# Weights loaded in place, a zero-padded first block, scaling two steps ahead, low products last

### What does this kernel compute?

```python
for t in range(S):                                   # S = 768
    state = alpha[:, :, t, :, None] * state + einsum('bhd,bhe->bhde', k[:, :, t], v[:, :, t])
    y[:, :, t] = einsum('bhd,bhde->bhe', q[:, :, t], state)
x = y.transpose(0, 2, 1, 3).reshape(3072, 384)
h = x @ w_in;  g = h * clip(h + 3, 0, 6) / 6;  x = g @ w_out       # first MLP
h = x @ w_in2; g = relu(h) ** 2;               out = g @ w_out2    # second MLP
```

### Which lines change?

- Weights are loaded straight into the place of their low part (`w_in_raw` lies where `w_in_lo` lies); the high part is copied out of it and the low part is made in place. No load of a first-MLP group waits for a split any more. Loads for the second MLP wait until the last use of the group in the first.
- The first block reads values that were padded with zeros on the host, so that the output falls in the rows of `x_parts` at once: 12 output matmuls for a tile in place of 8, and no `tails` DMAs for these four tiles. All its inputs have places of their own, and tiles 4 and 5 load without waiting.
- Range checks of the first four tiles move behind step 0; the first states are copied by ScalarE, not VectorE; GpSimd makes the low parts of the first two weight groups behind its four `scale`s.
- `scale` moves from one step ahead of the scores to two, `make_decays` from two steps to three.
- `hidden` and `project` issue their products by kind and not by tile of rows; `project` starts when the high part is there, and waits for the low part before its last three products.
- Inputs of the tile after next are loaded ahead of a tile's `tails` moves, except for a block's last tile. Low weight parts are made one step later than high ones.

```diff
-W2_AT = {FG * (n // 2 + 1) + 2 * (n % 2): n for n in range(len(W_ORDER))}
-W_STAGES = 2
+DECAYS_LEAD = 3
+SCALE_LEAD = 2
+W2_AT = {FG * (n // 2 + 1) + 2 * (n % 2) + 2: n for n in range(len(W_ORDER))}
...
-        w_in_lo = sb("w_in_lo", [P, KT, FF], F32R)
+        w_in_raw, w_in_lo = sb_after("w_in_lo", [P, KT, FF], "w_in_raw", [P, KT, FF])
-        w_out_lo = sb("w_out_lo", [P, FT, DM], F32R)
+        w_out_raw, w_out_lo = sb_after("w_out_lo", [P, FT, DM], "w_out_raw", [P, FT, DM])
-        x_parts = sb("x_parts", [P, 2, 2, KT, BLK], F32R)
+        first_v, x_parts = sb_after("x_parts", [P, 2, 2, KT, BLK], "first_v", [P, 2, BATCH, PAD_W])
...
             def load_w(n):
...
                 if n < len(W_ORDER):
-                    if n >= W_STAGES:
-                        sp.wait_ge(w_hi_split, n - W_STAGES + 1)
-                        sp.wait_ge(w_lo_split, n - W_STAGES + 1)
+                    src = w_in1 if kind == "in" else w_out1
...
+                    used = STEPS - FT + FG * (g + 1)
+                    if kind == "in":
+                        sp.wait_ge(h_made, used)
                     else:
+                        sp.wait_ge(g_free, 2 + used)
...
-            for t in range(BATCH):
-                move_tails(t)
-            load_w(2)
-            for t in (4, 5):
+            for t in range(BATCH):
                 load_decays(t)
                 load_keys(t)
                 load_values(t)
+                if t >= 2:
+                    load_w(t - 2)
...
...
             for t in range(BATCH):
                 scale(t)
-                if t == 1:
-                    split_w(0)
+            split_w(0)
             split_w(1)
             for g in range(2 * STEPS):
                 low(g)
-                if g < STEPS:
-                    for t in tiles_at(g, -1):
-                        scale(t)
+                for t in tiles_at(g, -SCALE_LEAD):
+                    scale(t)
...
                 if g == 0:
-                    check_ranges(3)
+                    for t in range(BATCH):
+                        check_ranges(t)
...
-                    for t in tiles_at(g, -2):
-                        make_decays(t)
-                    for t in tiles_at(g, 0):
-                        decay_state(t)
-                        mask(t)
+                for t in tiles_at(g, -DECAYS_LEAD):
+                    make_decays(t)
+                for t in tiles_at(g, 0):
+                    decay_state(t)
+                    mask(t)
...
+            def attend_first(t):
+                bank_y = banks(t)[0]
                 wait_loaded(pe, v_loaded, t)
                 pe.wait_ge(masked, 2 * (t + 1))
+                for m in range(KT):
+                    for kind, j in enumerate((m, TAIL)):
+                        for half in range(2):
+                            last = nc.tensor.matmul(bank_y[HALF * half:HALF * (half + 1), m * TILE:(m + 1) * TILE],
+                                                    first_values(t)[:, kind, m, half, :], masked_t[:, half, j, :],
+                                                    start=kind == 0, stop=kind == 1)
+                last.then_inc(y_made, 1)
...
             def hidden(g):
...
-                for m in range(KT):
-                    for i, (w, part) in enumerate(((w_in_hi, 0), (w_in_hi, 1), (w_in_lo, 0))):
+                for i, (w, part) in enumerate(((w_in_hi, 0), (w_in_hi, 1), (w_in_lo, 0))):
...
+                    for m in range(KT):
...
             def project(g):
                 n, f = divmod(g, FT)
-                pe.wait_ge(g_lo, g + 1)
+                pe.wait_ge(g_hi, g + 1)
...
+                if f < FT - 1:
+                    for m in range(KT):
+                        product(m, w_out_hi, 0)
+                    for m in range(KT):
+                        product(m, w_out_lo, 0)
+                    pe.wait_ge(g_lo, g + 1)
+                    for m in range(KT):
+                        last = product(m, w_out_hi, 1)
...
-            score(0)
-            score(1)
-            attend(0)
-            add_up(0)
...
+            for t in range(BATCH):
+                score(t)
+                turn_keys(t)
+                attend_first(t)
+                add_up(t)
```

More of the change, by code:

```diff
@@ L36 @@
 KQ_W = 2 * PAIRS * TILE
-IN_W = ALPHA_W + KQ_W + DM
+ATT_W = ALPHA_W + KQ_W
+IN_W = ATT_W + DM
+PAD_W = 2 * KT * P
 RANGE_MAX = 1e30
@@ L79, in sb, with sb_after @@
             return ctx.enter_context(nc.sbuf_tensor(name, shape, dt))
+        def sb_after(name, shape, before, before_shape):
+            with nc.sbuf_tensor(before, before_shape, F32) as first:
+                pass
+            return first, sb(name, shape, F32R)
         def pb(name):
@@ L119, in slot @@
         def slot(t):
-            s = slot_of(t)
-            return inputs[:, s, :] if s < 2 else x_flat[:, (s - 2) * IN_W:(s - 1) * IN_W]
+            return x_flat[:, t * ATT_W:(t + 1) * ATT_W] if t < BATCH else inputs[:, t % 2, :]
         def pairs(ap):
@@ L143, in values, with first_values @@
         def values(t):
-            return slot(t)[:, ALPHA_W + KQ_W:IN_W]
+            return inputs[:, t % 2, ATT_W:IN_W]
+        def first_values(t):
+            return first_v[:, 1, t, :].rearrange("p (a b c d) -> p a b c d", a=2, b=KT, c=2)
         def banks(t):
@@ L157, in half_rows @@
             return slice(HALF * half, HALF * half + HD)
+        W_RAW, W_HI, W_LO = range(3)
         def w_slot(n, part):
@@ L161, in w_slot @@
             if kind == "in":
[L162 to L172, removed]
+                return (w_in_raw, w_in_hi, w_in_lo)[part][:, :, g * FG * P:(g + 1) * FG * P]
+            return (w_out_raw, w_out_hi, w_out_lo)[part][:, g * FG:(g + 1) * FG, :]
         init_pool = sem("init_pool")
@@ L176, in chunked_program @@
         act_warm = sem("act_warm")
[L177 to L180, removed]
+        a_loaded = [sem(f"a_loaded{i}") for i in range(BATCH + 2)]
+        kq_loaded = [sem(f"kq_loaded{i}") for i in range(BATCH + 2)]
+        v_loaded = [sem(f"v_loaded{i}") for i in range(BATCH + 2)]
+        w_loaded = [sem(f"w_loaded{i}") for i in range(len(W_ORDER))]
         w_hi_split = sem("w_hi_split")
@@ L224, in wait_w_loaded @@
             k, m = divmod(n, len(W_ORDER))
-            engine.wait_ge(w_loaded[W_STAGES * k + m % W_STAGES], 16 * (m // W_STAGES + 1))
+            engine.wait_ge(w_loaded[m], 16 * (k + 1))
         def tiles_at(g, after):
-            n, f = divmod(g, FT)
-            return [BATCH * (n + 1) + c for c in range(BATCH) if n < NBLK - 1 and f - after == SCORE_AT[c]]
+            scored_in = [(n * FT + SCORE_AT[c], BATCH * (n + 1) + c) for n in range(NBLK - 1) for c in range(BATCH)]
+            return [t for at, t in scored_in if max(at + after, 0) == g]
         block = ctx.enter_context(nc.Block())
@@ L246, in load_values @@
             def load_values(t):
-                if t > 3 and prior_of(t) < TILES - BATCH:
-                    sp.wait_ge(u_made, prior_of(t) + 1)
-                sp.dma_start(values(t), v_in[t, :, :]).then_inc(v_loaded[slot_of(t)], 16)
+                if t < BATCH:
+                    sp.dma_start(first_v[:, 1, t, :], v_first[t, :, :]).then_inc(v_loaded[slot_of(t)], 16)
+                    return
+                if BATCH + 2 <= t < TILES - BATCH + 2:
+                    sp.wait_ge(u_made, t - 1)
@@ L301, in _ @@
                 load_values(t)
-            load_w(3)
+                if t >= 2:
+                    load_w(t - 2)
+            load_decays(4)
+            load_keys(4)
+            load_values(4)
+            load_w(2)
+            load_w(3)
+            load_decays(5)
+            load_keys(5)
+            load_values(5)
+            for n in range(4, len(W_ORDER)):
+                load_w(n)
             for t in range(BATCH, TILES):
[L304 to L307, removed]
+                if t % BATCH == BATCH - 1:
+                    move_tails(t)
                 if t + 2 < TILES:
@@ L311, in _ @@
                     load_values(t + 2)
+                if t % BATCH < BATCH - 1:
+                    move_tails(t)
             for n in range(len(W_ORDER), 2 * len(W_ORDER)):
@@ L428, in _ @@
             act.wait_ge(act_warm, 1)
[L429 to L441, removed]
+            for t in range(BATCH):
+                copy_keys(t)
+                x_high(t)
+                first_state(t)
+                if t in (1, 2):
+                    split_w(t - 1)
             for g in range(2 * STEPS + LAG):
@@ L594, in _ @@
                     evacuate(n - 1)
[L595 to L604 removed]
+                for t in tiles_at(g, -DECAYS_LEAD):
+                    make_decays(t)
+                for t in tiles_at(g, 0):
+                    decay_state(t)
+                    mask(t)
+                for t in tiles_at(g, 1):
+                    x_low(t)
+                    if t < TILES - BATCH:
+                        update_state(t)
                 for m, at in W1_AT.items():
[L606 removed]
```

(92 more changed lines are left out.)

179 lines of the change are left out of this document (75 added, 104 removed).

### What did one profiled run look like?

One profiled execution on the slowest core, in us unless ns is written; L12 is line 12 of the kernel. 1 busy time (PEld: TensorE's weight loads), 2 busy tenths in 40 slices (PEclk: granted clock), 3 DMA queues, 4 the chain that ended last, 5 costly groups with the idle time before them and its releaser, 6 DMA issues.

```text
span 943.6 us, 12633 instructions
## 1 busy us (share of the span) xinstructions
PE 893.6 (95%) x4946; PEld 736.6 (78%) x4946; DVE 351.1 (37%) x506; ACT 335.6 (36%) x596; POOL 315.0 (33%) x250
## 2 busy tenths in 40 slices
PE   4579879999999999999999999999999999999997
PEld 3468768878788887877788888888888888888886
DVE  7476435553553465255314332121121221221111
ACT  3245233332433334243335452342333333332322
POOL 6233314332433334243332333333332333323332
PEclk9689989999999999999999999999999999999999
DMA  8243420231122113203012200000000000000000
GB/s 257 67 147 93 126 84 6 58 99 52 48 57 57 48 54 102 54 21 84 15 62 71 97 34 1 1 34 1 13 22 1 34 1 0 34 1 1 34 1 34
DMA packets 21467, 47.30 MB, mean 50 GB/s; under 512 B 4000, under 2 KB 11680, under 8 KB 21408
## 3 DMA queue, kind: packets, MB, share of 16 engines
q1 hardware_dynamic: 21408, 46.50, 16.7%
HBM read 39.41 MB, written 4.72 MB: 47 GB/s over the span
## 4 chain that ended last, share of the span: by engine, by line
PE 88%; DVE 3%; issue 3%; DMA 2%; POOL 1%; SPq 1%; ACT 1%; POOLq 0%; DVEq 0%; ACTq 0%
PE h_ps L685 41%; PE o_ps L699 39%; PE att_ps L630 3%; PE att_ps L652 2%; PE att_ps L656 2%; PE att_ps L638 1%; DMA x_mid<-w_out 1%; DMA x_mid<-w_in 1%; SPq L278 1%; DVE x_mid L476 1%; PE att_ps L666 1%; DMA inputs<-att_in 1%; DVE masked_t L499 1%; POOL g_parts L340 0%; DVE h_act L527 0%
## 5 line engine op out<-in xcount | busy, mean ns | idle before, releaser
L340 POOL TENSOR_TENSOR g_parts<-h_act,g_parts 128x512 fp32r<-128x512 f32 x192 | 249.2, 1298 | 599.0 <-ACT g_parts L396 598.8
L685 PE MATMUL h_ps<-x_parts,w_in_hi 128*128 128x512 f32 x1152 | 362.9, 396 | 6.3 <-DMA x_parts<-tails 6.3
L699 PE MATMUL o_ps<-g_parts,w_out_hi 128*128 128x512 f32 x1152 | 354.9, 389 | 0.3 <-POOL g_parts L340 0.2
L685 PEld LDWEIGHTS h_ps<-x_parts,w_in_hi 128*128 128x128 f32 x1152 | 215.1, 190 | 51.3 <-issue 7.1
L699 PEld LDWEIGHTS o_ps<-g_parts,w_out_hi 128*128 128x128 f32 x1152 | 216.1, 188 | 45.9 <-POOL g_parts L340 1.1
L396 ACT ACTIVATE g_parts<-h_act 128x512 fp32r<-128x512 f32 x192 | 121.3, 632 | 292.6 <-PE o_ps L699 248.7
L685 PE MATMUL h_ps<-x_parts,w_in_lo 128*128 128x512 f32 x576 | 225.3, 391 | 0.0
L699 PE MATMUL o_ps<-g_parts,w_out_lo 128*128 128x512 f32 x576 | 224.0, 389 | 0.0
L530 DVE SCALAR_TENSOR_TENSOR h_act<-h_ps,h_gate 128x512 f32<-128x512 f32 x96 | 66.3, 691 | 288.5 <-ACT h_gate L391 288.5
L527 DVE SCALAR_TENSOR_TENSOR h_act<-h_gate,h_ps 128x512 f32<-128x512 f32 x96 | 65.7, 685 | 190.5 <-ACT h_gate L388 190.4
L685 PEld LDWEIGHTS h_ps<-x_parts,w_in_lo 128*128 128x128 f32 x576 | 109.2, 190 | 23.5
(11 more groups left out here) (97 smaller groups left out, 393.3 us busy)
## 6 DMA issues: line engine op xcount, KB each, us to landing
inputs<-att_in SPq DMA_DIRECT2D x22, 451.5 KB, 4.4
inputs<-att_in SPq DMA_DIRECT2D x22, 448.0 KB, 5.4
result<-inputs SPq DMA_DIRECT2D x18, 256.0 KB, 2.4
inputs<-v_in SPq DMA_DIRECT2D x22, 192.0 KB, 5.3
x_mid<-w_in SPq DMA_DIRECT2D x4, 768.0 KB, 5.9
x_mid<-w_out SPq DMA_DIRECT2D x4, 768.0 KB, 9.3
inputs<-w_in SPq DMA_DIRECT2D x4, 768.0 KB, 4.4
inputs<-w_out SPq DMA_DIRECT2D x4, 768.0 KB, 4.4
```

What stands on the lines that cost most here:

```text
L340: nc.gpsimd.tensor_tensor(g_parts[:, g % 2, 1, :], h_act[:, g % 2, :], g_parts[:, g % 2, 0, :].bitcast(F32), ALU.subtract).then_inc(g_lo, 1)
L685: last = nc.tensor.matmul(h_ps[g % 2][:, :], w[:, m, cols], x_parts[:, n % 2, part, m, :], start=m == 0 and i == 0, stop=m == KT - 1 and i ...
L699: last = nc.tensor.matmul(o_ps[m][:, :], w[:, f, cols], g_parts[:, g % 2, part, :], start=f == 0 and i == 0, stop=f == FT - 1 and i == 2)
```

### How long did it take before?

| | |
|---|---|
| time, median of 3 | 947.07 us |
| the profiled execution's own time | 945.41 us |
| its span in the profile | 943.6 us |
| TensorE (PE) busy | 893.6 us (95%) |
| VectorE (DVE) busy | 351.1 us (37%) |
| ScalarE (ACT) busy | 335.6 us (36%) |
| GpSimd (POOL) busy | 315.0 us (33%) |
| mean granted TensorE clock | 0.981 of full speed |

### What was expected?

The prediction took TensorE to bound the kernel from 450 to 900 us, with gains only in its idle and slow-clock time before: 7.5 + 4 + 12 + 4 + 0.5 = 28 us, 947.07 - 28 = 919 us, between 911 and 931.

### What happened to the run time?

The edit saved 2.6% of the run time.

The changed kernel takes 921.37 us (median of 4 runs, 921.02 to 921.85), against 946.26 us of the kernel before in 4 runs. The ratio is 0.9737 (95% interval 0.972 to 0.9754): 24.9 us less. The profiled execution took 921.02 us, with a span of 919.3 us and a mean granted clock of 0.988; TensorE (PE) is busy for 888.9 us of it.

A forecast was written before the change was run, and what follows sets the result against it.

The forecast's parts named there:

- the opening: Time before 65.4 us: 7.5 us less before the first hidden step, 4 us less from 43.6 to 65.4 us.
- all behind it: From 65.4 us to the end: gains of 12 us, 4 us and perhaps 0.5 us, 16.5 us forecast.
- TensorE has no room in the second half: 450 to 900 us: TensorE busy for 449.59 of 450 us, so reordered products find nothing to fill; no gain.
- the half microsecond of the forecast: End of the kernel: perhaps 0.5 us less.
- The first block, forecast at 7.5 us: Opening block: without tails' DMAs and with a faster VectorE scan, first hidden step near 36 us, not 43.59; 7.5 us less.
- Late inputs and the row of range checks: 43.6 to 65.4 us: earlier loads remove the wait before a score; four range checks cost about 2 us; gain 4 us.
- 100 to 160 us: That stretch: weight loads no longer wait for a staging place; gain 12 us of 13.5 us idle and slow-clock loss.
- Scaling a step earlier: 160 to 450 us: removes short pauses before scores, 5.8 us idle; net gain 4 us, as scans precede masks.
- the feared lateness of the masks: 160 to 450 us: decay scans precede the same step's mask on VectorE, which comes just when TensorE needs it.
- The sum of five terms: Whole kernel: 7.5 + 4 + 12 + 4 + 0.5 = 28 us less.
- The strongest way to the other side: Scans delay 15 masks by about 3 us each, freed transfers crowd first inputs: 964 us; slower by over 0.2%, chance 0.03.

### Why the time fell by 24.9 us, and where the prediction was right and wrong

The main cause: TensorE bounds the kernel, and the change took away nearly all of its idle and slow-clock time behind the first block. Between 65.4 and 900 us it was idle for 15.4 us before, and at a clock of 0.91 for 60 us, which costs 5.4 us more; after, it is idle for 0.0 us and the clock is full. The spans differ by 24.3 us (943.6 and 919.3 us), and these 20.8 us are most of it. The opening gave only 3.4 us: tile 4's output began at 67.39 us before and at 64.03 us after; from there to the end the kernel after is 20.9 us shorter. With three parts of the change undone together (loads of weights that wait for splits, the leads, the inputs ahead of the tails) the kernel took 940.71 us, and TensorE lost 15.1 us of the 20.8 us again between 65.4 and 900 us; the other 5.7 us no run brought back. The forecast was 28 us less and 919 us. Its total held, its shares didn't: the opening was put too high, all behind it too low, and that the two errors partly cancelled was luck.

**TensorE has no room in the second half: right.** It was busy for 449.59 of 450 us from 450 to 900 us, and for all 450 after. With the products and the wait for the low part put back in the old order, the kernel took 921.74 us against 921.37 us, so the new order brings next to nothing. At the end, from the start of the last hidden step to the end of the last project step, it took 8.77 us before and 8.33 us after: the half microsecond of the forecast.

**The first block, forecast at 7.5 us: 2.6 us.** The first hidden step began at 43.59 us before and at 40.99 us after, and not near 36 us. The reasons named were right: the wait of 6.3 us for the tails is gone, and the scan of 4.43 us takes 1.25 us. What failed is what the sum left out, the new order of the work. VectorE now makes a tile's low part ahead of the decay scans of the tile after next, and waits for TensorE's output and ScalarE's high part: 12.8 us in four waits (5.3 us in two before). The first two, 7.1 us, stand ahead of scans that it had made beside the matmuls before. With the scans ahead of the low part, one swap of two lines, the first hidden step began at 34.95 us, about where the forecast had it, and the kernel took 913.05 us, 8.3 us less. The padding itself paid: without it, and with the tails' transfers in their old place, the kernel took 926.94 us, 5.6 us more, and its first hidden step waited 6.4 us for the tails.

The clock took part in it, though it doesn't set the two kernels apart, as the granted clock up to 43.6 us was 0.84 in both. In the kernel after, TensorE paused for 0.9 to 3.3 us before each group of output matmuls; the groups of 24 for the first three tiles took 2.84 us each, and the fourth, behind the shortest pause, 1.54 us. With the scans ahead, the range checks spread over the steps and the second tile's decays loaded earlier, the pauses were 0.5 to 1.9 us, and only the first group was slow (2.83 us, then 1.53 us three times). The Trainium skill, "TensorE: Matmul & The Clock Gate", Part 1, names 1.2 GHz the cold clock and 2.4 GHz the warm one; the durations agree, with a ratio of 1.8.

**Late inputs and the row of range checks, forecast at 4 us: 0.8 us** (the 3.4 us of the opening less the 2.6 us). The inputs came early as forecast, and the pause of 5.3 us before tile 4's score became one of 1.0 us, but its cause was read wrongly. It was laid to inputs that arrived late. In the kernel before VectorE had made tile 4's decays by 52.81 us, and GpSimd scaled the tile only from 57.01 us on, behind the low part of step 1, for whose high part it had waited 4.08 us:

```profile
50.88 1.93 DVE L481 TENSOR_TENSOR_SCAN inputs<-inputs,seeds 112x516 f32<-112x516 f32 x1
55.79 1.26 POOL L340 TENSOR_TENSOR g_parts<-h_act,g_parts 128x512 fp32r<-128x512 f32 x1 [4.08 <-ACT g_parts L396]
57.01 1.18 POOL L334 TENSOR_TENSOR inputs<-inputs 112x512 f32<-112x512 f32 x1
```

With the old leads in the changed kernel, and the inputs as early as there, the pause was 10.1 us (longer, because the row of range checks now holds that low part back). So early inputs alone don't remove it; what removed it is the lead of two steps, by which GpSimd scaled tile 4 from 47.09 us on, ahead of that low part.

The cost of the range checks in a row was taken for 2 us and is larger: ScalarE was at them from 45.35 to 53.3 us, ten squares with the two of tile 4, and then split a weight group. TensorE waited 3.8 us for the activation behind them, and its clock was then low up to about 60 us (0.50 from 56 to 60 us). With the checks spread over the steps the kernel took 918.01 us, 3.4 us less.

**100 to 160 us, forecast at 12 us for the weight loads that no longer wait for a staging place: the gain came, 13.5 us, and the reason was wrong as given.** With that wait put back alone the kernel took 921.74 us, 0.4 us more. In the trace before, ScalarE did stand 9.0 us for a weight group, but that load went out 0.1 us after the input loads ahead of it (at 114.24 us), so that it wasn't a staging place that held it then. It was late because it stood in one queue behind six transfers of tails of 0.6 us each and three input loads, and these behind a decay scan that VectorE made ahead of the low part. A chain through a queue isn't cut at one link only: the loads without waits, the new leads and the order of loads each cut it somewhere. With all three undone the kernel took 940.71 us, and the stretch lost 4.1 us idle and had a clock of 0.94, 7.7 us in all of the 13.5; with the leads alone undone it lost 1.2 us at full clock, with the order of loads alone 0.2 us at 0.97. How the 7.7 us divide stays open. For the other 5.8 us the traces point to a part that was never undone, the low weight parts made one step later: in the kernel before VectorE stood 12.6 us for the same weight group, made its low part (1.76 us) and only then the mask for which TensorE waited 5.3 us; with the low part behind the mask that wait was 0.7 us. This isn't shown by a run of its own.

**Scaling a step earlier, forecast at a net 4 us from 160 to 450 us: 5.8 us, right in kind.** The pauses before scores went, and the feared lateness of the masks didn't come: no wait for a mask is left from 65.4 us on. That rests on a part of the change to which the prediction gave no term, the loads of the next inputs ahead of the tails. With the tails ahead again the kernel took 936.32 us, 15 us more, and VectorE waited 24.1 us for inputs: an input load was issued at 72.16 us in place of 66.08 us, since the queue first stands for the tails' data and then issues six transfers. The leads alone, put into the kernel before, brought nothing (946.48 us against 946.38 us): the pauses before scores were exchanged for waits for masks, 15.9 us in seven from 65.4 us on, where there had been one of 5.3 us. In the changed kernel they are worth 13.5 us, as without them it took 934.90 us; about 3 us of these lie ahead of tile 4's output, and 10 us behind it.

So two parts, the leads and the order of loads, are worth 13.5 and 15.0 us when either is taken out, and the leads alone are worth nothing; the order of loads alone was not tried in the kernel before. The sum of five terms had no place for this, nor for the 1.2 us idle from 65.4 to 100 us that went too; it came out near because the opening was put too high by 8.1 us (11.5 forecast, 3.4 measured) and all behind it too low by 4.4 us (16.5 forecast, 20.9 measured). The strongest way to the other side, each of 15 masks late by 3 us, happened in kind, but smaller, to the leads in the kernel before: 9 waits for masks of 19.1 us together, one of them of 8.1 us, which took away their gain and no more.

### What carries over to other kernels?

Starting a stage earlier paid here only when its inputs arrived earlier too: look at what stands ahead of them in the transfer queue before you count the gain, and change both. In an opening where nothing is buffered ahead, write each engine's program as one line of time: an operation that waits for another engine, placed ahead of one that needn't wait, can cost the whole wait, and more where TensorE's clock falls for it. Before you lay a pause to late inputs, look what the engine that prepares them did when they had arrived. To price a cause, undo it alone; a wait seen on the chain of waits may cost nothing once another link of the same chain is cut.

### What did the runs show of the hardware?

VectorE's scan over 112x516 elements takes 1.23 us by itself. In the kernel before one took 4.42 us, while GpSimd made the low part of a weight group of 128x1536 (14.14 to 17.67 us); the second scans of tiles 2 and 3 took 2.16 us beside GpSimd's scaling. Both rows are from the timeline of the kernel before:

```profile
14.34 4.42 DVE L476 TENSOR_TENSOR_SCAN x_mid<-x_mid,seeds 112x516 f32<-112x516 f32 x1
```

```profile
14.14 3.53 POOL L345 TENSOR_TENSOR w_in_lo<-x_mid,w_in_hi 128x1536 fp32r<-128x1536 f32 x1 [0.24 <-ACT w_in_hi L419]
```

The Trainium skill, "GPSIMD Engine Reference", section 1 (Specifications), says that GpSimd's SBUF interfaces are shared with VectorE and contended where VectorE reads two SBUF inputs, as the scan does. The trace agrees, and adds a size: 3.6 times the time in the worst case here. In each case the scan grew by nearly the time that it shared with GpSimd: the 4.42 us are 3.19 us above 1.23 us, with 3.33 us shared; the 2.16 us are 0.93 us above it, with 1.08 us shared. In the kernel after, a second scan at 128.91 us took 2.26 us, 1.03 us more than alone, with 1.18 us shared with a low part on GpSimd. So the scan came nearly to a stop beside GpSimd.

Six transfers of 16 KB cost the queue 3.77 us to issue, about 0.6 us each, and a load behind them waits for that whatever its own size.
